# Per-head softmax reciprocals: one 12-column transpose per pair of heads, parked in DRAM and read back broadcast, in a fused attention and MLP kernel

**Profile.** One profiled execution on the slowest core, in us unless ns is written; L12 is line 12 of the kernel. 1 busy time (PEld: TensorE's weight loads), 2 busy tenths in 40 slices (PEclk: granted clock), 3 DMA queues, 4 the chain that ended last, 5 costly groups with the idle time before them and its releaser, 6 DMA issues.

```text
span 806.0 us, 15424 instructions
## 1 busy us (share of the span) xinstructions
PE 797.3 (99%) x5378; PEld 732.8 (91%) x5378; DVE 643.7 (80%) x1224; ACT 489.9 (61%) x896; POOL 406.7 (50%) x362
## 2 busy tenths in 40 slices
PE   8999999999999999999999999999999999999998
PEld 7999999999988989998998999998999999999997
DVE  6999999999988886666666679997677887878666
ACT  4888888889988866755655678877432222222221
POOL 3243443165578865534353365974494763919000
PEclk9999999999999999999999999999999999999999
DMA  6774474564441101100200201110200202100102
GB/s 158 164 178 120 105 184 107 120 168 116 110 111 46 37 2 53 53 1 27 79 1 27 71 9 28 53 53 2 67 27 1 79 1 59 34 27 27 42 33 83
DMA packets 64995, 53.65 MB, mean 67 GB/s; under 512 B 30016, under 2 KB 52544, under 8 KB 64928
## 3 DMA queue, kind: packets, MB, share of 16 engines
q1 hardware_dynamic: 63824, 52.15, 24.9%
q10 hardware_dynamic: 1104, 0.62, 0.3%
HBM read 27.30 MB, written 3.15 MB: 38 GB/s over the span
## 4 chain that ended last, share of the span: by engine, by line
PE 95%; DVE 3%; ACT 1%; issue 1%; DVEq 0%; ACTq 0%
PE ps L932 37%; PE ps L960 16%; PE ps L974 12%; PE ps L758 8%; PE ps L741 8%; PE ps L708 5%; PE ps L711 4%; PE ps L804 1%; PE ps L805 1%; PE ps L781 1%; PE ps L675 1%; PE ps L827 1%; PE ps L725 1%; DVE gl L1987 0%; PE ps L983 0%
## 5 line engine op out<-in xcount | busy, mean ns | idle before, releaser
L932 PE MATMUL ps<-th,wh 128*128 128x256 f32 x840 | 239.0, 285 | 0.2 <-DVE pair L1923 0.2
L932 PE MATMUL ps<-th,wl 128*128 128x256 f32 x840 | 237.7, 283 | 0.0
L932 PE MATMUL ps<-tl,wh 128*128 128x256 f32 x840 | 237.7, 283 | 0.0
L932 PEld LDWEIGHTS ps<-th,wh 128*128 128x128 f32 x840 | 160.9, 192 | 3.9 <-DVE pair L1918 0.8
L932 PEld LDWEIGHTS ps<-tl,wh 128*128 128x128 f32 x840 | 161.0, 192 | 2.0
L932 PEld LDWEIGHTS ps<-th,wl 128*128 128x128 f32 x840 | 161.0, 192 | 0.0
L2488 POOL TENSOR_TENSOR wl<-wraw,wh 128x448 fp32r<-128x448 f32 x80 | 104.1, 1326 | 1.3
L1781 DVE TENSOR_SCALAR_CACHE_REDUCE sf<-ps 128x768 f32<-128x768 f32 x96 | 91.6, 954 | 12.7 <-PE ps L711 9.4
L1790 DVE TENSOR_TENSOR ptl<-ps,pth 128x512 fp32r<-128x512 f32 x144 | 94.9, 684 | 5.1 <-ACT pth L1181 4.7
L1181 ACT ACTIVATE pth<-ps 128x512 fp32r<-128x512 f32 x144 | 82.7, 588 | 23.2 <-PE ps L758 17.2
L2469 POOL TENSOR_TENSOR wraw<-corner,wraw 128x256 f32<-128x256 f32 x20 | 17.3, 863 | 145.6 <-DMA wraw<-in_moe_w_val 85.2
(11 more groups left out here) (156 smaller groups left out, 1789.3 us busy)
## 6 DMA issues: line engine op xcount, KB each, us to landing
k<-atile SPq DMA_DIRECT2D x30, 192.0 KB, 3.2
q<-atile SPq DMA_DIRECT2D x28, 192.0 KB, 3.4
o1raw<-in_moe_w_out SPq DMA_DIRECT2D x8, 512.0 KB, 4.0
vnat<-in_v SPq DMA_DIRECT2D x16, 192.0 KB, 3.3
wraw<-in_moe_w_in SPq DMA_DIRECT2D x24, 128.0 KB, 2.4
moved<-osb SPq DMA_DIRECT2D x16, 192.0 KB, 4.0
wraw<-in_moe_w_val SPq DMA_DIRECT2D x24, 128.0 KB, 2.6
o2raw<-in_moe_w_out SPq DMA_DIRECT2D x12, 256.0 KB, 3.0
```

The lines of the kernel that those rows point to most:

```text
L932: last = pe.matmul(dst[:, 0:HC], a[w][:, j, kt, :], b[c][:, j, kt, :], start=(opened and kt == 0 and i == 0), stop=(kt == KH - 1 and i == ...
```

**Timings so far.**

| | before |
|---|---|
| time, median of 3 runs (lowest, highest) | 810.61 us (808.26, 810.91) |
| span of the profiled execution | 806.0 us |
| busy TensorE (PE) / weight loads | 797.3 us (99%) / 732.8 us (91%) |
| busy VectorE (DVE) | 643.7 us (80%) |
| busy ScalarE (ACT) | 489.9 us (61%) |
| busy GpSimd (POOL) | 406.7 us (50%) |
| chain that ended last | PE 95%, DVE 3%, ACT 1%, issue 1% |
| granted TensorE clock | full in all 40 slices |
| between 100 and 150 us | PE busy 49.95 of 50, DVE 46.54, ACT 42.24, POOL 20.85; DMA share 0.63 |
| between 300 and 350 us | PE busy 50.00 of 50, DVE 33.24, ACT 33.23, POOL 29.50; DMA share 0.15 |

**Computes.**

```python
mask = q_assign[:, :, :, None] == k_assign[:, :, None, :]
scores = scale * np.matmul(q, k.transpose(0, 1, 3, 2))
scores = np.where(mask, scores, -1000000000.0)
scores = scores - np.max(scores, axis=-1, keepdims=True)
attn = np.exp(scores)
attn = attn / (np.sum(attn, axis=-1, keepdims=True) + 1e-09)
out = np.matmul(attn, v)                              # (B, H, S, D)
x = out.transpose(0, 2, 1, 3).reshape(B * S, H * D)
h = x @ w_in                                          # first MLP: piecewise quadratic curve g(h)
x = g(h) @ w_out
xn = x / sqrt(mean(x * x) + 1e-6) * rms_g             # second MLP: gated
out = (silu(xn @ w_gate) * (xn @ w_val)) @ w_out2
```

**Change tried.** The reciprocals of both heads of a pair stand side by side in `rec` (12 columns). In the odd block, between the transposes of the next q and k and those of the masks, TensorE transposes them once into 12 x 128 (`turn`); ScalarE copies that out of PSUM (`row_out`); SyncE writes it to a DRAM buffer (`park`) and, at the start of the next even block, reads each head's row of 768 back into 64 partitions of `rsb` (`land`). VectorE forms the reciprocals of the odd head earlier in its block. GpSimd's widening, the six transposes and ScalarE's copy of `rsb` are gone. The semaphore declarations, head 1 and head 14 are left out below.

```diff
-        rec = place("rec", [P, 2, 8], F32, C0, 1344)
+        rec = place("rec", [P, 2, NT], F32, C0, 1344)
...
+        recrow = place("recrow", [2 * NT, P], F32, O10, 2 * HB + 1536)
+        recpark = nc.dram_tensor("recpark", (2, S), F32, kind="Internal").ap()
         mskin = place("mskin", [P, NT, 2 * NC], F32R, C0, 1664)
+        recrow_last = place("recrow_last", [2 * NT, P], F32, C0, 1664)
...
-        def spread_slot(fixed):
-
-            return ps_w[1] if fixed == NH else ps_s
+        rec_slot = ps_o[0:2 * NT, 1, HALF:HALF + P]
 
         def spreads(u, fixed):
 
 
 
             eng.wait_ge(constants_made, 1)
+
+        def pairs_up(u, fixed):
+
+            return u == 1 and (fixed is None or 1 <= fixed < NH)
...
+                def park():
+                    if not pairs_up(u, fixed):
+                        return
+                    apart(sp)
+                    sp.wait_ge(reciprocals_copied, pair + 1)
+                    sp.dma_start(recpark.rearrange("s (t p) -> (s t) p", p=P), (recrow_last if fixed == NH - 1 else recrow)[:, :]).then_inc(reciprocals_parked, 16)
+
+                def land():
+                    if not spreads(u, fixed):
+                        return
+                    apart(sp)
+                    sp.wait_ge(reciprocals_parked, 16 * pair)
+                    if fixed != 2:
+                        sp.wait_ge(attention_written, 2 * (pair - 1))
+                    for s in range(2):
+                        sp.dma_start(rsb[s * D:(s + 1) * D, :], recpark[s:s + 1, :].to_broadcast([D, S]))\
+                          .then_inc(reciprocals_spread, 16)
...
                 own = work(n, u, fixed, pair)
                 if u == 0:
+                    own.land()
...
                     own.send_masks()
+                    own.park()
...
-                if t == 0 and spreads(u, fixed):
-                    pe.wait_ge(reciprocals_copied, pair)
...
-            def spread(at):
+            def turn(at):
                 n, u, fixed, pair = at
-                if not spreads(u, fixed):
+                if not pairs_up(u, fixed):
                     return
-                pe.wait_ge(reciprocals_widened, pair)
-                if scored(n, 0, fixed, 0):
-                    pe.wait_ge(scores_cut, NT * (n + 1) + 1)
-                if fixed == NH:
-                    pe.wait_ge(probs_low, UNITS * NH)
-                for t in range(NT):
-                    last = pe.transpose(spread_slot(fixed)[:, t // 3, (t % 3) * P:(t % 3 + 1) * P],
-                                        rsb[:, t * P:(t + 1) * P], ident[:, :])
-                last.then_inc(reciprocals_spread, 1)
+                pe.wait_ge(output_copied, n)
+                pe.wait_ge(reciprocals_done, n + 1)
+                pe.transpose(rec_slot, rec[:, :, :].rearrange("p s t -> p (s t)"), ident[:, :]).then_inc(reciprocals_turned, 1)
...
                         pe.wait_ge(mask_staged, n + 3)
+                    if pairs_up(u, fixed):
+                        pe.wait_ge(reciprocals_copied, pair + 1)
...
                 if u == 0:
-                    spread(here)
                     probs_t(here, 1)
...
                     transpose_qk(here)
+                    turn(here)
                     mask_t(here)
...
-                    pe.wait_ge(reciprocals_copied, ATT - 1)
...
-                                    pe.wait_ge(reciprocals_copied, ATT)
+                                    pe.wait_ge(probs_low, UNITS * NH)
...
             up_part(0, 0)
+            turn(at(15))
...
-            spread(at(16))
...
-                def spread_out():
-                    if spreads(u, fixed):
-                        act.wait_ge(reciprocals_spread, pair)
-                        act.activation(two(rsb[:, :]), spread_slot(fixed)[:, :, 0:HALF], ACT.Copy).then_inc(reciprocals_copied, 1)
+                def row_out():
+                    if not pairs_up(u, fixed):
+                        return
+                    act.wait_ge(reciprocals_turned, pair + 1)
+                    if fixed != 1:
+                        act.wait_ge(reciprocals_spread, 2 * 16 * pair)
+                    act.activation((recrow_last if fixed == NH - 1 else recrow)[:, :], rec_slot, ACT.Copy).then_inc(reciprocals_copied, 1)
...
                     own.masks()
+                    own.row_out()
...
-            head16.spread_out()
...
-                        dve.wait_ge(reciprocals_widened, pair)
+                        dve.wait_ge(reciprocals_turned, pair)
...
                     own.masks()
                     own.cut(0)
+                    own.reciprocals()
                     own.low(0)
                     own.low(1)
                     own.cut(1)
                     own.qk_low()
                     own.low(2)
                     own.cut(2)
-                    own.reciprocals()
...
             head15.low(1)
+            head15.reciprocals()
...
-                        pool.wait_ge(reciprocals_copied, pair)
+                        pool.wait_ge(reciprocals_spread, 2 * 16 * pair)
...
-                    if u == 1 and on(fixed, "pt"):
-                        pool.wait_ge(reciprocals_done, n + 1)
-                        pool.wait_ge(outputs_added, n)
-                        if fixed != 1:
-                            pool.wait_ge(attention_written, 2 * pair)
-                        carried(pool)
-                        pool.tensor_scalar(rsb[:, :].rearrange("p (t s d) -> p t s d", t=NT, s=2),
-                                           rec[:, :, 0:NT].rearrange("p s t -> p t s").unsqueeze(3)
-                                           .to_broadcast([P, NT, 2, D]), 1.0, 0.0, ALU.mult, ALU.add).then_inc(reciprocals_widened, 1)
```

More of the change, by code:

```diff
@@ L236, in build @@
         reciprocals_done = sem("reciprocals_done")
-        reciprocals_widened = sem("reciprocals_widened")
+        reciprocals_turned = sem("reciprocals_turned")
+        reciprocals_copied = sem("reciprocals_copied")
+        reciprocals_parked = sem("reciprocals_parked")
         reciprocals_spread = sem("reciprocals_spread")
-        reciprocals_copied = sem("reciprocals_copied")
         attention_written = sem("attention_written")
@@ L509, in load_out2 @@
                 sp.dma_start(o2raw[f % NO2][:, :], w_out2[f * P:(f + 1) * P, :]).then_inc(out_loaded[f % NO2], 16)
-            SyncWork = namedtuple("SyncWork", "weights_ahead assemble next_qk next_v move_half send_masks behind")
+            SyncWork = namedtuple("SyncWork", "weights_ahead assemble next_qk next_v move_half send_masks behind park land")
             def work(n, u, fixed, pair):
@@ L575, in behind @@
                         load_out1(0)
-                return SyncWork(weights_ahead, assemble, next_qk, next_v, move_half, send_masks, behind)
+                def park():
[14 more added lines that the diff above has]
+                          .then_inc(reciprocals_spread, 16)
+                return SyncWork(weights_ahead, assemble, next_qk, next_v, move_half, send_masks, behind, park, land)
             def blk(n, u, fixed, pair):
@@ L618, in _ @@
             head1.send_masks()
+            head1.park()
             blocks(sp, blk)
             head14, head15, head16 = (work(*at(n)) for n in range(NH - 2, NH + 1))
+            head14.land()
             head14.weights_ahead()
@@ L624, in _ @@
             head15.move_half()
+            head15.park()
+            head16.land()
             head16.move_half()
@@ L1052, in _ @@
             scores(at(1), 0)
+            turn(at(1))
             mask_t(at(1))
@@ L1076, in _ @@
             blocks(pe, blk)
-            spread(at(14))
             probs_t(at(14), 1)
@@ L1170, in second_t_hi @@
                     act.activation(some(th[1][:, j], r), some(t_source(1, j), r), ACT.Copy).then_inc(second_high, 1)
-            ScalarWork = namedtuple("ScalarWork", "high exp spread_out output assembled qk_high first_high first_assemble first_masks masks first_t second_t")
+            ScalarWork = namedtuple("ScalarWork", "high exp row_out output assembled qk_high first_high first_assemble first_masks masks first_t second_t")
             def work(n, u, fixed, pair):
@@ L1257, in second_t @@
                         second_t_hi(first, count)
-                return ScalarWork(high, exp, spread_out, output, assembled, qk_high, first_high, first_assemble, first_masks, masks, first_t, second_t)
+                return ScalarWork(high, exp, row_out, output, assembled, qk_high, first_high, first_assemble, first_masks, masks, first_t, second_t)
             def blk(n, u, fixed, pair):
@@ L1263, in blk @@
                 if u == 0:
-                    own.spread_out()
                     own.first_t(4)
@@ L1473, in _ @@
             head1.masks()
+            head1.row_out()
             head0.exp(5)
@@ L1490, in _ @@
             head14.high(0)
-            head14.spread_out()
             head14.high(1)
@@ L1509, in _ @@
             head15.output()
+            head15.row_out()
```

(3 more changed lines are left out.)

**After the run.** Change in run time: +1.7%.

| | before | after |
|---|---|---|
| time, median of 5 runs (lowest, highest) | 808.26 us (807.42, 810.91) | 823.11 us (820.35, 823.86) |
| ratio after/before, 95% interval | | 1.0169 (1.0148 to 1.0190) |
| span of the profiled execution | 806.0 us | 821.9 us |
| busy PE / DVE / ACT / POOL | 797.3 / 643.7 / 489.9 / 406.7 us | 800.2 / 648.7 / 485.7 / 398.4 us |

The medians differ by 14.85 us (823.11 - 808.26). Other executions of the changed kernel took as long with a mean granted clock of 1.0.

The account below looks back on a forecast made before the run. TensorE was taken to bound the attention stage. Inner pairs +0.2, last two groups -1.0 and ScalarE's lost copy -0.5 summed to about -1.3 us, giving 809.4 us, range 806.4 to 812.0.

Parts of the forecast that it names:

- TensorE bounds the attention stage: Attention stage: TensorE busy for nearly all of every 50 us, with 95% of the chain that ended last.
- the new transpose would wait behind VectorE's cut and reciprocals: Odd block, ahead of the mask transposes: TensorE goes on near 105.4 us, 0.7 us later than before, new transpose included.
- the six transposes taken away would give 0.66 us back in each pair: Start of every second block: six overlapping transposes leave TensorE's queue, 0.66 us a pair, 5.3 us over eight pairs.
- the balance of the inner pairs: Six inner pairs: the 0.7 us delay eats the whole 0.66 us gained in each, about +0.2 us together.
- the last two groups would keep 0.5 us each: Last two groups of six transposes, where the schedule is another: about 0.5 us kept each, -1.0 us in the sum.
- the start of the MLP would gain 0.5 us from ScalarE's lost copy: Near the end: ScalarE loses a 0.79 us copy between two activations of the hidden chain; 0.5 us credited.
- the wait of 1.23 us: Near the end: TensorE's idle time for the hidden chain, behind the 0.5 us credited for ScalarE's lost copy.
- GpSimd's widening as off the path: GpSimd's widening of 0.84 us was said to lie off the path; its removal got no term in the sum.
- The way to the other side that was named: ScalarE's small copy, behind the late transpose, delays the next high part: another 0.6 us in each of six pairs, 813 us.

**Why the prediction was wrong.**

The prediction was 809.4 us, range 806.4 to 812.0, most likely no change. Measured were 823.11 us against 808.26 us: slower by 1.69%, outside the range. It had given that side a chance of 0.16.

**The main cause** that the runs show is the wait of TensorE for VectorE's reciprocals in front of the new transpose, 7.0 us in eight waits, in a stage that has no slack on TensorE. With the transpose reading a constant, so that it waits for nothing of VectorE, the kernel took 816.92 us, 6.2 us less than the changed kernel's 823.11 us, and the attention stage was level with the kernel before to within 0.1 us. The other 8.6 us (816.92 less the 808.32 us of the kernel before on the same chip) were lost behind attention, from the first steps of the MLP on, and only a part of them is explained: GpSimd there runs ahead and slows VectorE.

**That TensorE bounds the attention stage, and that the new transpose would wait behind VectorE's cut and reciprocals.** Right, and the place was named. The size was put at 0.7 us for each inner pair; in the pair read here the mask transposes came 0.88 us later. From the end of the cut to their own end the reciprocals took 0.52 us (109.84 to 110.36) and not the 0.39 us used; the addition for the sum took 0.29 us instead of 0.17 us.

**That the six transposes taken away would give 0.66 us back in each pair.** This step failed, and with it the balance of the inner pairs ("+0.2 us together"). By the starts of neighbours they cost 0.66 us, but the products behind them need low parts that VectorE makes in one run of 1.28 us, and the transposes had filled that wait. After the change 0.08 us of the 0.66 us came back. With five of the six transposes taken from the kernel before, the copy behind them kept at its old size, the time was 809.63 us, ratio 1.0004 (0.9985 to 1.0023), where 4.4 us would have been expected from 0.11 us each. Over the six inner pairs TensorE fell back by 4.4 us and not by 0.2 us.

**That the last two groups would keep 0.5 us each.** At head 14 TensorE gained about 0.65 us. At the start of the MLP it gained 0.55 us, but with five of six transposes taken from the kernel before the same gain was gone again 9 us later. The new transposes of heads 1 and 15, in schedules of their own, were left out of the sum: they waited 1.46 and 1.45 us, and moved TensorE about 1.7 and 1.1 us back.

**That the start of the MLP would gain 0.5 us from ScalarE's lost copy.** This step failed too, and in sign: the wait of 1.23 us that the copy was to shorten became 1.84 us, and between the first matmul of the MLP and the third group of its down products the lag grew by 6.8 us. In the kernels that had the change it grew by 5.2 to 6.8 us, whether the new transpose waited or not, and by 3.8 us in the one with the constant transpose and GpSimd held back in three places; in the kernel before with one transpose of six it grew by 0.1 us.

The prediction took GpSimd's widening as off the path. But GpSimd's queue had stood behind it at the end of attention: without it, GpSimd's additions started ahead of VectorE's low part, which then took 2.68 us instead of 0.68 us. With two waits that hold GpSimd there the low part took 0.68 us again and TensorE's next step was 1.6 us nearer to before, but the median fell by 1.7 us only, to 821.43 us, within the noise (ratios to before 1.0169, 1.0148 to 1.0190, and 1.0152, 1.0120 to 1.0183). With a third wait, for the second chunk of the MLP's input, it was 820.25 us. With the constant transpose the same three waits took the time from 816.92 to 813.12 us (ratios 1.0102, 1.0066 to 1.0138, and 1.0044, 1.0022 to 1.0066). That GpSimd and VectorE hold each other up here is shown; that it makes most of the loss behind attention is not. The Trainium skill, on its page "SBUF — State Buffer", section "Who interferes with whom", says that a VectorE instruction with two inputs in SBUF contends with a GpSimd instruction that reads SBUF, and that the order of issue decides who waits. The traces agree: started first, the low part took 0.68 us and GpSimd's addition 2.23 us; started second, the low part took 2.68 us and the addition 1.82 us.

**The way to the other side that was named**, ScalarE's small copy delaying the parts behind it by another 0.6 us per pair, was not it: the product behind that copy came only 0.09 us later relative to the mask transposes.

**The transfers** were not a cause: with the read-back cut to 16 of 768 columns the kernel took 823.07 us, with all transfers kept and only the wait gone attention was level with the kernel before, and GpSimd never waited for a read-back.

**What stays open.** The wait explains 6.2 us. Holding GpSimd in three places gave 2.9 us (with the wait) and 3.8 us (without it) in the medians, but in the traces, up to the third group of down products, 0.1 to 1.2 us with the wait and 2.2 us without it; part of the medians' difference can be the passage between the two MLPs. With both treated, 813.12 us stand against 808.3 to 810 us for the kernel before, and that rest was not pulled apart. VectorE forms the reciprocals of head 15 earlier than before in every kernel that had the change, ahead of six of that head's low parts; what that alone costs was not tried. In the passage between the two MLPs some traced executions lose 2 us and others none, that of the kernel with five transposes fewer among the losers; what decides it was not tried. Nor was forming the reciprocals ahead of the cut, or turning them from another PSUM bank at a later place. Behind the mask transposes the new one would write the bank that ScalarE then reads; the Trainium skill, on "PSUM — Partial Sum Buffer", section "PSUM bank collisions raise a hardware error", says that two engines must not be in one bank and group of 32 partitions at the same time. No run here shows it.

**What to carry to other kernels.**

On an in-order queue that is busy nearly all of a stage (here 49.95 of 50 us), instructions taken away are worth their own time only if what follows them is ready sooner: look at the producer of the next operand, here VectorE's 1.28 us for two low parts, before crediting 0.66 us. A new instruction with one more wait, however short (0.1 us), costs the lateness of its producer, and it costs that everywhere it stands, so the written-out first and last blocks have to be priced as the loop is. Work taken from an engine that is off the path changes when its other work runs: ask what its queue now does early, and beside which VectorE instructions. One traced execution can differ from the next of the same kernel by as much as the effect looked for: here about 2 us came and went in a passage that the change does not touch.

**What the runs showed of the hardware.**

A transpose with 12 stationary columns took 269 ns on TensorE, the same as one with 128 (272 ns); only its weight load was shorter, 85 ns against 140 ns. By the starts of neighbours either costs 0.11 us.

VectorE's low part of 128 x 512 took 0.68 us alone or started first, and 2.68 us when GpSimd's addition had started first, longer than that addition lasted (1.82 us): it ended behind a second GpSimd instruction. The low parts with one input in PSUM took 0.68 to 0.69 us each while GpSimd was adding.

In the profiled execution after the change the granted clock fell with nothing of the change yet run. Windows of the kernel after (PE, weight loads, DVE, ACT, POOL busy us, then PEclk, DMA share, GB/s):

```profile
18.00:20.00 2.00, 1.60 (x15) 1.32 (x14) 1.99 (x4) 1.99 (x2) 0.03 (x1) 1.00 0.61 148
20.00:22.00 2.00, 2.00 (x13) 2.00 (x13) 1.68 (x5) 2.00 (x6) 1.49 (x2) 0.66 0.05 12
22.00:24.00 2.00, 2.00 (x9) 1.90 (x8) 0.97 (x3) 1.09 (x3) 0.00 (x0) 0.50 0.26 49
```

0.50 is the lower level, 1.2 GHz; the dip, until about 27.4 us, cost 3.0 us. In the kernel before TensorE was busy for the same 1.60 us between 18 and 20 us and 2.00 us in each of the next two windows, at a granted clock of 1.00 in all three. Most of the other profiled executions show no such dip in this place; the one with the constant transpose and three waits was 1.4 us late after one.
